# Channel products, combine and the low part of the end rows: their places in the tiles of batches 2 and 3

## The edit

For batches 2 and 3, TensorE's channel products in tiles 0 and 1 move ahead of the transposes of P and of the key transposes. VectorE's combine in these tiles moves ahead of the mask (in tile 2 it stood there already). The low part of the end rows, which was taken at the end of tile 4, is taken in tile 0 of the next batch for all batches, behind the odd sums; that of the last batch (after the tiles) stays where it was.

```diff
@@ TensorE, one tile
-                transpose_probs(n)
-                if n + 4 < TILES:
-                    transpose_qk(n + 4, 1)
                 if t == 0 and b >= 2:
                     channels(b - 2, 1)
                 if t == 1 and b >= 2:
                     channels(b - 2, 2)
+                transpose_probs(n)
+                if n + 4 < TILES:
+                    transpose_qk(n + 4, 1)
                 if t == 1 and b >= 1:
                     seq(b - 1, 0)
@@ VectorE, one tile
-                if t == 2 and b >= 2:
-                    combine(b - 2, 2)
+                if t < KT and b >= 2:
+                    combine(b - 2, t)
                 masked(n + 1)
-                if t < 2 and b >= 2:
-                    combine(b - 2, t)
...
                 if t == 0 and b >= 1:
                     odd(b - 1, 0)
-                    if b == 1:
-                        eo_low(0, 2)
+                    eo_low(b - 1, 2)
...
                 if t == 4:
                     odd(b, 1)
-                    if b >= 1:
-                        eo_low(b, 2)
```

## What the kernel has to compute

```python
# attention: B, H, S, D = 4, 8, 576, 64, window 64
scores = q @ k.T / sqrt(D)            # masked to 0 <= i - j < 64
x = softmax(scores) @ v               # (4, 576, 512) once the heads are joined
# block 1
u = x + real(fft(fft(x, axis=1), axis=2))
un = (u - mean(u)) / sqrt(var(u) + 1e-6)
x = u + relu(un @ w_ch1) @ w_ch2      # 512 -> 2048 -> 512
# block 2: token mixing, then 512 -> 1536 -> 512
```

## The kernel as it stood

| | |
|---|---|
| median of 3 runs | 939.36 us (939.11 to 941.93) |
| the profiled execution: time, span | 939.74 us, 937.9 us |
| TensorE matmuls, busy | 914.0 us (97%) |
| VectorE, ScalarE, GpSimd, busy | 331, 231, 181 us |
| 60 to 85 us: TensorE, VectorE, ScalarE busy | 23.66, 19.57, 19.16 of 25 us |
| 85 to 110 us | 25.00, 18.14, 19.60 of 25 us |
| 110 to 135 us | 22.14, 23.12, 17.51 of 25 us |
| share of TensorE in the chain that ended last | 93% |
| one sine copy (L1083), one combine (L1305 and L1306) | 0.36 us, 0.41 and 0.41 us |

### Profiler output for the unedited kernel

How to read it: one execution, slowest core, us unless ns; L and a number is a source line. 1 busy time by engine, 2 the same in 40 slices (tenths; PEclk the granted TensorE clock), 3 DMA queues, 4 the chain that set the end, 5 groups by cost and what they waited for, 6 DMA issues and landing times.

```text
span 937.9 us, 14531 instructions
## 1 busy us (share of the span) xinstructions
PE 914.0 (97%) x5778; PEld 818.4 (87%) x5778; DVE 330.9 (35%) x590; ACT 231.3 (25%) x537; POOL 181.1 (19%) x207
## 2 busy tenths in 40 slices
PE   7889999999999999999999999999999999999998
PEld 6778878889899989899999898889899999999997
DVE  5968796354222222222231224451212122221211
ACT  4866863232111111111111111311111121211110
POOL 1736568484000000000000783000000000000000
PEclk9999999999999999999999999999999999999999
DMA  9999545321100001001003454860010201010000
GB/s 209 223 195 211 154 128 177 107 90 45 52 1 34 35 1 41 28 1 68 1 1 110 129 170 124 275 208 18 1 68 1 67 0 67 0 67 1 34 1 35
DMA packets 109502, 74.45 MB, mean 79 GB/s; under 512 B 71872, under 2 KB 86912, under 8 KB 109444
## 3 DMA queue, kind: packets, MB, share of 16 engines
q1 hardware_dynamic: 105924, 68.84, 26.6%
q0 software_dynamic: 1152, 3.88, 1.2%
q10 hardware_dynamic: 2368, 0.92, 0.5%
HBM read 54.74 MB, written 18.88 MB: 78 GB/s over the span
## 4 chain that ended last, share of the span: by engine, by line
PE 93%; DVE 2%; SPq 2%; DMA 1%; issue 1%; ACT 0%; ACTq 0%; DVEq 0%
PE ps L693 29%; PE ps L695 28%; PE ps L694 28%; PE ps L790 2%; PE ps L762 2%; PE ps L718 2%; DMA k_in<-in_k 1%; PE ps L775 1%; SPq L371 1%; PE ps L738 1%; DVE unl L1361 0%; DVE sc L1249 0%; DVE eo L1277 0%; DVE un L1345 0%; DVE ub L1479 0%
## 5 line engine op out<-in xcount | busy, mean ns | idle before, releaser
L1452 DVE SCALAR_TENSOR_TENSOR hl<-ps,hh 128x384 fp32r<-128x384 f32 x168 | 93.6, 557 | 426.9 <-ACT hh L1165 426.8
L693 PE MATMUL ps<-unh,w1h 128*128 128x384 f32 x672 | 229.3, 341 | 0.7 <-DVE unl L1361 0.5
L695 PE MATMUL ps<-unh,w1l 128*128 128x384 f32 x672 | 226.3, 337 | 0.0
L694 PE MATMUL ps<-unl,w1h 128*128 128x384 f32 x672 | 225.7, 336 | 0.0
L1165 ACT ACTIVATE hh<-ps 128x384 fp32r<-128x384 f32 x168 | 82.7, 492 | 516.6 <-PE ps L695 516.6
L695 PE MATMUL ps<-w2h,hl 128*128 128x512 f32 x504 | 199.3, 395 | 0.0
L694 PE MATMUL ps<-w2l,hh 128*128 128x512 f32 x504 | 198.9, 395 | 0.0
L693 PE MATMUL ps<-w2h,hh 128*128 128x512 f32 x504 | 195.9, 389 | 0.0
L693 PEld LDWEIGHTS ps<-unh,w1h 128*128 128x128 f32 x672 | 126.3, 188 | 7.2 <-issue 1.0
L694 PEld LDWEIGHTS ps<-unl,w1h 128*128 128x128 f32 x672 | 126.3, 188 | 5.0
L695 PEld LDWEIGHTS ps<-unh,w1l 128*128 128x128 f32 x672 | 126.1, 188 | 0.0
(11 more groups left out here) (130 smaller groups left out, 907.5 us busy)
## 6 DMA issues: line engine op xcount, KB each, us to landing
w_raw<-in_moe_w_ch SPq DMA_DIRECT2D x56, 256.0 KB, 3.7
xt<-x_out SPq DMA_DIRECT2D x20, 256.0 KB, 3.7
ub<-u_mid SPq DMA_DIRECT2D x6, 768.0 KB, 4.6
x_out<-ub SPq DMA_DIRECT2D x6, 768.0 KB, 3.6
q_in<-in_q SPq DMA_DIRECT2D x16, 256.0 KB, 5.4
v_in<-in_v SPq DMA_DIRECT2D x16, 256.0 KB, 4.8
yd<-x_out SPq DMA_DIRECT2D x16, 256.0 KB, 4.8
u_out<-yd SPq DMA_DIRECT2D x16, 256.0 KB, 3.1
```

Of the source, the lines that this page charges most:

```text
L693: mm(out_, lhs[0], rhs[0], start=first, stop=False)
L694: mm(out_, lhs[0], rhs[1], start=False, stop=False)
L695: return mm(out_, lhs[1], rhs[0], start=False, stop=last)
L1452: nc.vector.scalar_tensor_tensor(hl_[:, j % 2, :], ps[:, j % 2, 0:BLK], 0.0, hh_[:, j % 2, :].bitcast(F32), ALU.max, ALU.subtract)\
```

## Forecast, written ahead of the run

The prediction took TensorE, with almost no slack, as the bound: 4.2 us of holes closed against new waits of 2 x 0.5, 0.9, 1.7 and 2 x 1.5 us, sum +2.4 us; forecast 941.5 us, range 938.6 to 943.2.

## On the chip

Run time stayed within half a per cent, up by 0.47%.

The changed kernel took 944.27 us (median of 8 runs, 940.63 to 947.03) against 939.62 us before: a ratio of 1.0047, 95% interval 1.0032 to 1.0063. It is 4.65 us slower. Its profiled execution took 940.96 us, with a span of 939.2 us, against 939.74 and 937.9 us. That one execution of the change is among the quickest of the eight, which turns out to matter.

A forecast was written before the change was run, and what follows sets the result against it.

The forecast's parts named there:

- the three holes ahead of the transposes of P: TensorE, batches 2 and 3: idle holes of 1.34, 1.34 and 1.52 us, 4.2 us together, waiting for the next tile's mask.
- the low part ahead of the mask: VectorE: the mask ends at 77.77 us because it stands behind the end rows' low part, itself behind 0.92 us awaiting ScalarE.
- the next scores would then wait about 0.5 us for the copy of P: Tile 0: scores use the transposed P's banks; only key transposes now cover its copy, leaving about 0.5 us waiting per batch.
- the products of tile 1 would wait 0.9 and 1.7 us for the combine: TensorE, tile 1: channel products wait for the combine, 0.9 us in batch 2 and 1.7 us in batch 3.
- the sine copy behind the exponentials: ScalarE, tile 1: the combine needs the sine copy, which follows exponentials 2.46 us long, now starting some 0.9 us later.
- 1.5 us in each batch ahead of the sequence products: Late transposes of P make P's copy, the high part and low part hold up sequence products about 1.5 us per batch.
- Its sum of these, +2.4 us: Closed holes plus new waits: -4.2 + 2 x 0.5 + 0.9 + 1.7 + 2 x 1.5 = +2.4 us.
- the later stages pass it on: Stages behind batches 2 and 3 hand on the loss of 1.6 us in batch 2 and 0.8 us in batch 3.
- the range: Whole kernel: forecast time between 938.6 and 943.2 us.
- no difference beyond 0.3%: Whole kernel: time within 0.3% of before, chance 0.68; faster by over 0.3% 0.06, slower by over 0.3% 0.26.

## Afterwards

### Why the prediction was right in its waits and wrong in its time

The main cause of the slowdown is the order in tile 1 of batches 2 and 3. There the channel products wait for a combine that isn't ready, and the transposes of P, now behind those products, hold up the copy of P, the high part and the low part that the sequence products need. With that tile alone put back, tiles 10 and 11 took 15.04 us in place of 16.85 us, and the kernel 941.40 us, against 944.83 us for the whole change (median of all 15 executions) and 939.65 us before. The holes that this order leaves cost a second time, because TensorE's granted clock (the share of its full clock that it gets) falls behind them, to judge by the mean clocks in most executions: with matmuls that nobody reads laid into four of the holes, the same kernel took 942.78 us.

- The prediction said that the three holes ahead of the transposes of P, 4.2 us, would close. They did. With the low part of the end rows moved alone the two of tiles 10 and 15 closed already. The prediction told one reason for all three, the low part ahead of the mask; in tile 16 the trace of before has the layer norm's statistics there.
- It said that the next scores would then wait about 0.5 us for the copy of P in each batch: 0.55 us and 0.55 us in the trace.
- It said that the products of tile 1 would wait 0.9 and 1.7 us for the combine: 0.81 and 2.02 us. In batch 2 the reason was the named one, the sine copy behind the exponentials. In batch 3 it was not: the sine copy was done at 117.65 us, and the combine stood behind the layer norm's statistics on VectorE until 118.33 us. That 1.7 us came near is in part luck.
- It said 1.5 us in each batch ahead of the sequence products: 1.45 and 1.20 us.
- Its sum of these, +2.4 us, stands against 6.58 - 4.20 = +2.38 us of holes, +2.84 us between the tiles' starts and +3.11 us from tile 10 to the end. So its last clause, "the later stages pass it on", held. The waits alone would have put the kernel at some 942.7 us (939.62 + 3.11), inside the range.
- The step that failed is the sum itself: it has the waits as the whole change of the time, and no term for what idle time does to the granted clock. It gave no reason for putting that at nothing, though the trace of the kernel before has a fall too (0.83 over 50 to 60 us). In a second trace of the changed kernel, 2.02 us of idle TensorE were followed by about 3.4 us at 0.50 of the clock, and tiles 15 and 16 took 1.41 us more than in the trace whose clock was 1.00. Of the change's 15 executions 11 had a mean clock of 0.995 or less, against 6 of 32 before and 1 of 12 with the holes filled; filling them brought back 2.05 us (from 944.83 us).
- So 4.65 us came out in place of 2.1 us (the forecast of 941.5 us less 939.36 us; its sum of +2.4 us would have given 941.76 us). The direction was right, but 944.27 us lies above the range, and no difference beyond 0.3% was called the likeliest case. That the first trace of the change ran at full clock hides this: its span is only 1.3 us above the one of before, because tile 10 began 1.81 us earlier. That start goes with the clock too: 72.14 and 72.25 us in the two of all six traces (two of the changed kernel, one each of the four others) whose clock stayed at 1.00 from 50 to 60 us, 73.95 to 75.22 us in the four where it fell there. The instructions up to there are the same in all kernels, so this part is not the change's; what sets off that fall in some executions no run shows.

What stays open is which of the holes brings the clock down. With the low part moved alone there was a hole of 2.62 us in tile 16 (and one of 0.85 us in tile 11), and 2 of 12 executions had a mean clock of 0.995 or less; with tile 1 put back, a hole of 0.55 us before one of 2.44 us, it was 5 of 12. These counts are small, and the holes weren't filled one by one. Nor does a mean clock tell the fall in tile 16 from the one at 50 to 60 us, which four of the six traces have; only the comparison between kernels does.

### What to carry to other kernels

On an engine that is nearly full, work moved ahead into a hole helps only if its own inputs are ready there: follow them back through the other engines' lists, and ask too what the work that it pushes back was feeding. Here one tile passed this test and the next, with the same edit, did not. Price a hole in TensorE by its length and by what the granted clock does behind it, and look at the clock of many executions before reading a difference from one trace.

### What the runs showed of the hardware

The clock's fall was not certain: the same hole of 2.02 us was followed by a granted clock of 1.00 in one execution of the changed kernel and of 0.50 in another. The Trainium skill, "TensorE: Matmul & The Clock Gate", Part 1, states that its clock gate has two levels, 1.2 and 2.4 GHz, and that the monitor's window runs freely, so that the same kernel can meet it differently from run to run. The traces agree on the levels (within a stretch whole microseconds show 0.50 or 1.00, and other values only where a fall or a rise lies in one) and on the spread between executions; how the window lay in either of them no run here shows.

The low part of the end rows took 1.21 us at 79.86 us, beside 0.69 us before the change. GpSimd was at its fold of the even sums then, as its timeline in the changed kernel shows.

```profile
79.74 0.79 POOL L555 TENSOR_TENSOR eo<-eo 128x255 f32<-128x255 f32 x1
```

The Trainium skill, "SBUF — State Buffer", section "Who interferes with whom", states that a VectorE instruction with two SBUF inputs contends with a GpSimd instruction that reads SBUF. Both operations are of that kind, and the 0.52 us agree with it. The trace of before shows the operation both ways: 0.69 us at 75.95 us, where GpSimd was idle, and 1.21 us at 45.87 us, beside the same fold (0.79 us from 45.73 us).
